# Recurrent outputs with tokens on partitions, attention outputs in column tiles, and mixer steps dealt out by load

## The edit

In the recurrence the three transposes of a unit become four (the scale is transposed too), the padded copy `kb` goes, and the output product has its operands exchanged, so that tokens lie on partitions. The scratch holds tokens by features. Batch 0's rows of it and the first three weights are loaded while the recurrence ends, into buffers that both parts share.

In the second part the input is transposed on TensorE, 18 transposes for each batch. The two heads of a pair share one output bank, each in a column half, with the values as the stationary operand; the pair is copied, transposed back and scaled. The gates are computed in three parts over three steps, GpSimd's splitting of the channel weights waits for the first gates and goes in pieces of 512 columns. Projections of the second pair and of the second halves come later and one at a time, 33 steps take the place of 34, and the mixer's turns are dealt out by an estimate of each step's load. The identity products of the residual are 256 columns wide instead of 320.

```diff
 def turn(a):
     for x in (KEY, BVEC, AVEC):
-        m = tr(o[:, x, :], pack1[...], ident[0:R, 0:R])
+        tr(o[:, x, :], pack1[...], ident[0:R, 0:R])
+    m = tr(o[:, 3, :], scale[0:R, a % PS, :], ident[0:R, 0:R])
...
 def outputs(y):
-    for j in range(nh):
-        mm(o, head(0, j), rvmat[:, y % RING, j, :], start=(j == 0), stop=False)
     for c in range(CPB):
         q = slice(c * C, (c + 1) * C)
-        mm(o[:, q], snt[0:R, y % 2, c, 0:R], pack2[0:R, y // B % P2, b, REC, q], start=False, stop=False)
+        mm(o[q, 0:R], pack2[0:R, y % P2, REC, q], snt[0:R, y % 2, c, 0:R], start=True, stop=False, ...)
     for j in range(nh):
-        m = mm(o, head(1, j), rumat[:, y % 2, j, :], start=False, stop=(j == nh - 1))
+        mm(o[:, j * D:(j + 1) * D], rvmat[:, y % RING, j, :], kbc[:, y % RING, 0, j * D:(j + 1) * D], ...)
+    for j in range(nh):
+        m = mm(o[:, j * D:(j + 1) * D], rumat[:, y % 2, j, :], kbc[:, y % RING, 1, j * D:(j + 1) * D], ...)
...
+if k == NUNIT - 2:                                   # SyncE, in the recurrence
+    for i in range(3):
+        for p0, rows, w in weight_rows(wqkvg, i):
+            sp.dma_start(wraw[p0:p0 + rows, i, :], w).then_inc(wraw_in[i], 16)
+if k == NUNIT + 1:
+    ...
+    load_x(sp, x_dram, 0, xin, x_in)
...
-NSTEP, ATT = 34, 6
+NSTEP, ATT = 33, 5
...
 def mlp_turns(j):
-    n = 2 * PIECES + 2
-    return range(j * n // NSTEP, (j + 1) * n // NSTEP)
+    total = sum(attention_load(i) for i in range(NSTEP)) + 17 * TURNS
+    def turns_till(j):
+        if j == NSTEP:
+            return TURNS
+        return min(TURNS, max(0, round((total * j / NSTEP - sum(attention_load(i) for i in range(j))) / 17)))
+    done = [max(turns_till(i) for i in range(k + 1)) for k in (j, j + 1)]
+    return range(done[0], done[1])
...
+def turn_x(a, h, i):                                 # TensorE; ScalarE copies, VectorE subtracts
+    for w in range(NBLK // 2):
+        m = tr(o[:, w * P:(w + 1) * P], xin[:, h * (NBLK // 2) + w, i * P:(i + 1) * P], ident[:, :])
...
-def attend(a, n):
+def attend(a, k):
     for j in range(u + 1):
-        m = mm(o[:, 0:HD], probt[:, n % 2, j * P:(j + 1) * P], val[:, j, e * HD:(e + 1) * HD], ...)
+        for el in range(2):
+            e = 2 * pair + el
+            m = mm(o[el * HD:(el + 1) * HD, 0:P], val[:, j, e * HD:(e + 1) * HD], probt[:, el, j * P:(j + 1) * P], ...)
+def turn_back(a, k):
+    tr(o[:, 0:P], oraw[:, k % 2, :], ident[:, :])
...
 for n in range(W_QKV, len(WPARTS)):                  # GpSimd
+    if n == W_O:
+        pool.wait_ge(gated, 1)
     pool.wait_ge(w_sem[n], 16 * len(WPARTS[n][1]))
-    nc.gpsimd.tensor_copy(d[:, 0, :], staged(n))
-    nc.gpsimd.tensor_tensor(d[:, 1, :], staged(n), f(d[:, 0, :]), ALU.subtract)
+    for q in pieces(n):
+        nc.gpsimd.tensor_copy(d[:, 0, q], staged(n)[:, q])
+        m = nc.gpsimd.tensor_tensor(d[:, 1, q], staged(n)[:, q], f(d[:, 0, q]), ALU.subtract)
...
-if j == 6:
-    gates(a)
+if n in (1, 2, 3):
+    gates(a, n - 1)
```

More of the change, by code:

```diff
@@ L308, in _ @@
                     sp.wait_ge(free_v, v_pos["Y", y] + 1)
-                    sp.dma_start(xt_dram[b, H0[g] * D:H0[g] * D + R, u * P:(u + 1) * P], ystage[0:R, y % 3, :])\
+                    sp.dma_start(x_dram[b, u * P:(u + 1) * P, H0[g] * D:H0[g] * D + R], ystage[:, y % 3, 0:R])\
                       .then_inc(y_out[y % 3], 16)
+                if k >= 0 and live(k + 3):
+                    load_values(k + 3)
+                if k == NUNIT - 2:
[3 more added lines that the diff above has]
+                if k == NUNIT + 1:
+                    last = NUNIT - B
+                    for i in range(3):
+                        sp.wait_ge(y_out[i], ((last - i) // 3 + 1) * 16)
+                    load_x(sp, x_dram, 0, xin, x_in)
                 if k > 0 and (k + 1) % (G * B) == 0 and k + 1 < NUNIT:
@@ L776, with mixers @@
 VW = NX + NE
-def mixers(nc, sems, xt_dram, wqkvg_d, wo_d, wt1_d, wt2_d, wc1_d, wc2_d, consts, out):
-    id_d, eye3_d, neg_d, lower_d = consts
+def mixers(nc, sems, shared, x_dram, wqkvg_d, wo_d, wt1_d, wt2_d, wc1_d, wc2_d, consts, out):
+    eyes_d, neg_d, lower_d = consts
+    ident, probs, xin, wt, x_in, wraw_in = shared
     NU = NBLK * NE
@@ L795, in t_parts, with x_fills, qk_fills, v_fills @@
         return [(j, min(j + 4, w)) for j in range(0, w, 4)]
-    def mlp_turns(j):
-        n = 2 * PIECES + 2
-        return range(j * n // NSTEP, (j + 1) * n // NSTEP)
-    def late_turn(n):
-        return aunit(n - 2)[1] if PAIRU + 1 <= n - 2 < NU and n % 2 else None
+    def x_fills(j):
+        return [(j, i) for i in range(3)] if j < 2 else []
+    def qk_fills(j):
+        at = {2: ("q", 0, 0), 3: ("k", 0, 0), ATT - 1: ("q", 0, 1), ATT + 1: ("k", 0, 1),
+              ATT + 6: ("q", 1, 0), ATT + 10: ("k", 1, 0), ATT + 12: ("q", 1, 1), ATT + 14: ("k", 1, 1)}
+        return [at[j]] if j in at else []
+    def v_fills(j):
+        return {3: [0, 1], ATT - 1: [2, 3], ATT: [4, 5]}.get(j, [])
+    def attention_load(j):
+        n, load = j - ATT, 12 * len(qk_fills(j)) + 8 * len(v_fills(j)) + 3 * len(x_fills(j))
+        for k in (n, n + 1):
+            load += aunit(k)[1] + 1 if 0 <= k < NU else 0
+        if out_pair(n) is not None:
+            load += 1.5 * (aunit(2 * out_pair(n))[1] + 1)
+        return load + 22 * len(tokens_in_turns(1, n)) + (15 if j == NSTEP - 1 else 0)
+    TURNS = 2 * PIECES + 2
+    def mlp_turns(j):
+        total = sum(attention_load(i) for i in range(NSTEP)) + 17 * TURNS
[5 more added lines that the diff above has]
+        return range(done[0], done[1])
+    def late_turn(n):
+        u = (n - PAIRU) // 2 - 2
+        return u if n % 2 == 0 and 0 <= u < NBLK else None
+    def out_pair(n):
+        k = n // 2 - 1
+        return k if n % 2 == 0 and 0 <= k < NU // 2 else None
+    def back_pair(n):
+        k = n // 2 - 1
+        return k if n % 2 and 0 <= k < NU // 2 else None
+    def tokens_in_turns(a, n):
+        return [k for k in range(2) if n == (PAIRU + 3 if a and k == 0 else NU + 2)]
     fills = []
@@ L811, in mixers @@
             n = j - ATT
-            if a < B and 0 <= n + 1 < NU and n + 1 != PAIRU:
+            if a < B and 0 <= n + 1 < NU:
                 fills.append(("s", a, n + 1))
@@ L820, in mixers @@
             if a < B:
-                if n + 1 == PAIRU:
-                    fills.append(("s", a, n + 1))
+                fills += [("x", a, h, i) for h, i in x_fills(j)]
                 if late_turn(n) is not None:
                     fills.append(("ot", a, late_turn(n)))
[L825 to L830, removed]
+                fills += [("qk", a, x, pair, h) for x, pair, h in qk_fills(j)]
+                fills += [("v", a, w) for w in v_fills(j)]
+                if out_pair(n) is not None:
+                    fills.append(("o", a, out_pair(n)))
+                if back_pair(n) is not None:
+                    fills.append(("bk", a, back_pair(n)))
                 if 0 <= n < NU:
                     fills += [("t", a, n, i) for i in range(len(t_parts(n)))]
[L833 to L837, removed]
+                fills += [("G", a, k) for k in tokens_in_turns(a, n)]
+                if j == NSTEP - 1:
                     fills += [("h", a, k) for k in range(2)]
@@ L926, in mixers @@
         chain = sem("mchain")
-        gate_in, gate_exp = sem("gate_in"), sem("gate_exp")
+        gate_in, gate_exp, gated = sem("gate_in"), sem("gate_exp"), sem("gated")
         y_out = [sem(f"my_out{i}") for i in range(2)]
         block = ctx.enter_context(nc.Block())
[L931 to L938, removed]
+        WPARTS = [(wqkv[:, :, i, :], weight_rows(wqkvg_d, i)) for i in range(3)]
+        WPARTS += [(wo[:, :, i, :], weight_rows(wo_d, i)) for i in range(2)]
+        WPARTS += [(wc1[:, :, i, :], weight_rows(wc1_d, i)) for i in range(3)]
         WPARTS += [(wc2[:, :, i:i + 4, :].rearrange("p n a b -> p n (a b)"),
@@ L941, in mixers @@
         W_QKV, W_O, W_C1, W_C2 = 3, 5, 8, 11
-        w_sem = [sem(f"w_in{i}") for i in range(len(WPARTS))]
+        w_sem = wraw_in + [sem(f"w_in{i}") for i in range(W_QKV, len(WPARTS))]
         def staged(n):
-            to = val if n == 2 else (wt1, wt2)[(n if n < 2 else n - 1) % 2]
-            return to[:, :, :].rearrange("p a b -> p (a b)")[:, 0:math.prod(WPARTS[n][0].shape[2:])]
+            at = n * WN if n < W_QKV else (n - W_QKV) % 2 * NBLK * DTOK
+            return wt[:, at:at + math.prod(WPARTS[n][0].shape[2:])]
         def hi_lo(a, b):
@@ L958, in _ @@
         def _(sp):
[L959 to L964, removed]
             def load_w(n):
@@ L1055, in scores @@
                 if u % (NBLK // 2) == 0 and n % 2 == 0:
-                    freed(("qk", a, "k", pair, u // (NBLK // 2)))
+                    for x in "qk":
+                        freed(("qk", a, x, pair, u // (NBLK // 2)))
                 q = qs[:, e % 2, u * P:(u + 1) * P]
@@ L1148, in channels_out @@
                     th = slice(j * P, (j + 1) * P)
```

(77 more changed lines are left out.)

301 lines of the change are left out of this document (140 added, 161 removed).

## The computation

```python
for t in range(S):                                   # 1: recurrence, per batch and head
    y[t] = r[t] @ state
    Sa = state @ a[t]
    state = state * w[t][None, :] - outer(Sa, b[t]) + outer(v[t], k[t])
x = y.transpose(0, 2, 1, 3).reshape(4, 768, 320)
for e in range(4):                                   # 2: four causal attentions, width 64, top 2 gated
    a = softmax(mask(scale * (x @ wq[e]) @ (x @ wk[e]).T))
    out += gate[:, :, e] * (a @ (x @ wv[e]) @ wo[e])
x = out
u = x + (relu(x.T @ w_tok1) @ w_tok2).T              # 3: mixers over tokens (256) and channels (1536)
return u + relu(u @ w_ch1) @ w_ch2
```

## Where the time went without the edit

| what | value |
|---|---|
| time, median of 3 | 1426.06 us (1425.6 to 1430.52) |
| the profiled execution: its time, its span | 1431.22 us, 1429.4 us |
| busy: TensorE, its weight loads, VectorE, ScalarE, GpSimd | 90%, 77%, 50%, 34%, 23% |
| 120 to 660 us (recurrence): TensorE busy | 119.5 to 119.6 us of every 120, granted clock 1.00 |
| 700 to 710, and 710 to 723 us: TensorE busy, granted clock | 3.97 and 0.42 us, 0.50 and 0.50 |
| 740 to 760 us: TensorE, VectorE, GpSimd busy | 3.43, 19.04 and 15.71 us |
| 840 to 1000, 1000 to 1160, 1160 to 1320 us: TensorE busy | 150.1, 149.7, 150.4 us of 160 |
| 850 to 1320 us: transposes of probabilities | 246 in 38.6 us of TensorE |
| 720 to 820 us: GpSimd's splitting of the channel weights | 8.2 us copies and 19.0 us subtractions |

### One profiled run, no edit

One profiled execution on the slowest core, in us unless ns is written; L12 is line 12 of the kernel. 1 busy time (PEld: TensorE's weight loads), 2 busy tenths in 40 slices (PEclk: granted clock), 3 DMA queues, 4 the chain that ended last, 5 costly groups with the idle time before them and its releaser, 6 DMA issues.

```text
span 1429.4 us, 28988 instructions
## 1 busy us (share of the span) xinstructions
PE 1280.6 (90%) x11000; PEld 1094.6 (77%) x11000; DVE 710.7 (50%) x1957; ACT 483.8 (34%) x1394; POOL 335.6 (23%) x546
## 2 busy tenths in 40 slices
PE   1289999999999999999647889999999999999999
PEld 0167777777777777778546778989888988889898
DVE  6765665555555544444267624553344424555211
ACT  5243333333333332222143423332434324333211
POOL 4246727537537426200071000000000000000000
PEclk9999999999999999999777899999999999999999
DMA  7554263272362341310241010000100000000000
GB/s 145 145 106 92 77 135 80 68 149 62 91 131 56 77 91 31 77 35 15 70 147 51 1 34 1 10 10 1 43 8 3 11 26 18 10 1 10 10 10 19
DMA packets 115633, 77.15 MB, mean 54 GB/s; under 512 B 80818, under 2 KB 105514, under 8 KB 115498
## 3 DMA queue, kind: packets, MB, share of 16 engines
q1 hardware_dynamic: 115498, 75.29, 21.8%
HBM read 61.10 MB, written 14.16 MB: 53 GB/s over the span
## 4 chain that ended last, share of the span: by engine, by line
PE 37%; DVE 8%; ACT 4%; issue 1%; DMA 0%; SPq 0%; ACTq 0%; DVEq 0%
PE bank L954 18%; PE ybank L954 9%; PE bank L1084 4%; DVE qks L1347 2%; ACT qks L1224 2%; PE bank L1073 2%; PE sbank L1062 2%; DVE mx L1376 1%; PE sbank L1063 1%; ACT prob L1237 1%; DVE h L1390 1%; ACT h L1244 1%; DVE xts L1336 0%; DMA val<-in_wqkvg 0%; DVE probt L1435 0%
## 5 line engine op out<-in xcount | busy, mean ns | idle before, releaser
L954 PE MATMUL bank<-us,wc 128*128 128x256 f32 x1152 | 160.1, 294 | 4.3 <-DVE qks L1347 4.3
L954 PEld LDWEIGHTS bank<-us,wc 128*128 128x128 f32 x1152 | 150.0, 198 | 5.8 <-DVE qks L1347 4.7
L954 PE MATMUL ybank<-wc,h 128*128 128x320 f32 x864 | 147.2, 318 | 0.0
L954 PEld LDWEIGHTS ybank<-wc,h 128*128 128x128 f32 x864 | 132.7, 194 | 0.2
L1390 DVE SCALAR_TENSOR_TENSOR h<-bank,h 128x512 fp32r<-128x512 f32 x72 | 49.5, 692 | 151.7 <-ACT h L1244 151.6
L1084 PE MATMUL bank<-val,probt 128*128 128x64 f32 x672 | 90.7, 277 | 30.1 <-DVE probt L1435 16.3
L1237 ACT ACTIVATE prob<-sbank,nm 128x128 f32<-128x128 f32 (+5 forms) x84 | 53.4, 636 | 188.4 <-DVE nm L1377 188.4
L1084 PEld LDWEIGHTS bank<-val,probt 128*128 128x128 f32 x672 | 85.8, 198 | 35.1 <-issue 23.8
L696 DVE SCALAR_TENSOR_TENSOR stt<-cbank,total,bd 120x120 f32<-120x120 f32 (+1 forms) x216 | 70.0, 324 | 60.8 <-PE cbank L479 57.3
L324 POOL TENSOR_TENSOR amask<-pack,hm 120x384 f32<-120x384 f32 (+1 forms) x72 | 54.6, 760 | 183.5 <-PE rot L424 183.5
L479 PEld LDWEIGHTS cbank<-stt,phi 120*120 120x120 f32 (+1 forms) x408 | 55.1, 172 | 54.2 <-DVE stt L696 46.0
(11 more groups left out here) (149 smaller groups left out, 2869.3 us busy)
## 6 DMA issues: line engine op xcount, KB each, us to landing
pack<-in_em SPq DMA_DIRECT2D x12, 720.0 KB, 6.5
pack<-in_em SPq DMA_DIRECT2D x18, 480.0 KB, 4.6
rmask<-in_rz SPq DMA_DIRECT2D x48, 180.0 KB, 2.7
vtok<-in_vn SPq DMA_DIRECT2D x6, 640.0 KB, 7.2
out<-yst SPq DMA_DIRECT2D x24, 160.0 KB, 1.9
invs<-in_ident SPq DMA_DIRECT2D x6, 512.0 KB, 7.0
inv_scratch<-invs SPq DMA_DIRECT2D x6, 512.0 KB, 2.7
prob<-xt_scratch SPq DMA_DIRECT2D x4, 768.0 KB, 4.9
```

The costliest lines, as they stand in the source:

```text
L954: m = nc.tensor.matmul(o, l, rr, start=first and n == 0, stop=last and n == len(pairs) - 1)
```

## Forecast, written ahead of the run

The prediction took TensorE to bound the recurrence, waits the stretch around 700 to 760 us, then TensorE with pauses. Savings of 11 + 8 + 14 - 4 + 20 = 49 us gave 1377 us, range 1345 to 1405.

## Timing with the edit

The changed kernel takes 1415.38 us, median of 20 executions (1401.28 to 1431.64), against 1428.11 us before (1421.48 to 1442.56). That is 12.7 us less by the medians, where 49 us were forecast. The profiled execution took 1415.18 us, its span is 1413.3 us.

What follows compares the result with a forecast made beforehand.

Steps and rivals of the forecast that it cites:

- an even dealing, which should halve the 10 us of pauses: Second part's batches: dealing the mixer's turns by load, with narrower residual products, gives about 6 us a batch in three batches.
- 20 us in three batches: Second part: shorter attention products, more transposes, narrower residual products and the dealing by load together save 20 us.
- Attention products ... I take 100: Second part: with 64-column weights an attention product takes 100 ns in place of 134, about 6 us a batch.
- 11 us: Recurrence: cheaper chunk and head products, less a fourth transpose, save 0.15 us for each of 72 units.
- 8 us: Second part's start: the weights' 7.0 us of DMA and part of the splitting leave the chain, saving 8 us.
- 14 us: Second part's start: gates spread out and ahead of GpSimd no longer hold the chain from 740.1 to 756.5 us, saving 14 us.
- less 4 for GpSimd later: Batch 0's remaining attention shares its time with 27 us of GpSimd's splitting, which costs perhaps 4 us again.

## Looking back

### Why the prediction was wrong

The direction was right, the size was not: forecast were 1377 us and a saving of 49 us, measured 1415 us and about 13. The main cause of the measured outcome is a gain of 17.6 us at the start of the second part (11 to 18 by the traces of the other kernels) that stands nearly alone, because two other gains were lost: in the mixed batches (the three whose attention runs beside another batch's channel mixer) to score products placed close behind the key projections that they read, and in the recurrence to TensorE's clock. With three score products of a batch moved behind the mixer's turns the mixed batches fell from 171.5, 170.4 and 170.7 us to 164.7, 165.1 and 165.4; with the recurrence's per-head products widened as well, from 40 columns to 120 or 80, the clock stayed at 2.4 GHz there and the kernel took 1392.44 us.

- The step that failed most: "an even dealing, which should halve the 10 us of pauses", with the rest 20 us in three batches. The batches became 6.6 us longer. The pauses rose from 10.3 to 14.5 us in the second of them, though TensorE's work fell by 4.3 us. The prediction took the dealing by what it evens out and did not follow which projection each score waits for. The old kernel delayed the first score of the second pair behind the mixer's turns; the change took that out. ScalarE's four copies and VectorE's four subtractions of a key projection, about 4 us, were then nearly bare, and TensorE stood for 4.05 us. The dealing by load made it worse, as it left that projection's step without a turn: with the turns in equal numbers again, and nothing else undone, this pause was 2.79 us, all pauses 12.4 us, and the three batches took 8.1 us less.
- "Attention products ... I take 100" ns: they took 70 in place of 134, so this gain was undersized, 11 us a batch in place of 6. The Trainium skill, page "TensorEngine Tiling (Array Packing)", sections "Theoretical Speedup" and "Key Properties", says that two column tiles of 64 work independently, up to twice as fast; the trace agrees with 1.9 times. The new transposes took 5.6 us a batch in place of 5.
- "11 us" in the recurrence: at full clock it was more, 3.0 us for each block of 12 units and 18 us in all, by other terms than forecast. The head products saved nothing (146 to 149 ns an instruction in place of 128 forecast; before they had 144 and 152, and the forecast started from the 152 alone), the 32-column chunk products saved 0.46 us a unit where 0.1 was forecast (50 ns, from 107), and the transpose cost 0.26 us in place of 0.16. But only 4.4 us were there at the last output. One stretch of 24 us at 1.2 GHz inside the recurrence cost 10.5 us of it; in two kernels with the same recurrence whose profiled execution has no such stretch, the last output came 17 us ahead of before. With the recurrence's part of the change alone, the median was 1428.77 us against 1429.28, no gain to speak of; with the head products widened there, 1415.85 us. The prediction priced each instruction and took the clock of the rows before for granted. Why narrower products lower the clock stays open.
- "8 us" for the loads at the second part's start: the first projection's copy came 12.6 us after the recurrence's last output in place of 21.5, so 8.9 us. Right.
- "14 us" for the gates, less 4 for GpSimd later: with the gates in one step and GpSimd unhindered again, batch 0 took 8 to 10 us longer. Right, net.
- What is left of the shortfall, some 13 us by the medians, was not tested by itself. In the profiled execution of the last kernel (three scores moved and head products widened), 42 us shorter than that of before, the start gave 17.6 us and the recurrence 13.3, about as forecast or more; the three mixed batches gave 10.4 us in place of 20. TensorE's pauses there are 10.9 to 11.8 us a batch, more than the 10 us before and not half of them: one of 3.2 us behind an exponential and one of 2.1 us behind a projection's subtractions are the longest.

### What to carry to other kernels

When an operation moves in a software pipeline, list what each consumer waits for and what stands between the two on the engine in question; an exception in the order that looks arbitrary may be there to hide a drain. A price per instruction, read from rows at full clock, holds only as long as the clock does: after a change to the mix of a dense stretch, look at its granted clock first, and compare several executions, since their mean clock explains most of the spread. VectorE work on SBUF beside GpSimd's large operations should be moved away from them or GpSimd's pieces made short: here single gate operations took 1.2 to 3.0 us beside them, and 0.2 to 0.3 us otherwise.

### What the runs showed of the hardware

TensorE's clock can fall inside a stretch in which the engine hardly pauses: it went from 2.4 to 1.2 GHz at 483 us for 23.9 us, after 5 us with 0.26 us of pauses, as the second of a block's four units of two heads was put out. It does not in every execution: of five profiled kernels with per-head products of 40 columns three show such stretches and two none. With 80 or 120 columns the clock stayed at 2.4 GHz in both profiled kernels, and the mean clocks were higher: with the recurrence's part of the change alone 0.964 to 0.966 (four executions) against 0.941 to 0.966 (ten), with the whole change and the moved scores 0.968 to 0.972 (four) against 0.951 to 0.955 (six). The block of 12 units that would take 101.4 us then takes 102.1, where a block with such a stretch takes 111.9. The wide kernels ran on another chip than the narrow ones; the kernel before showed about the same clocks on both. The Trainium skill, page "TensorE: Matmul & The Clock Gate", Part 1, describes a gate of two levels that follows how busy TensorE has lately been. The trace agrees on the two levels, and the pauses alone would not have told of this fall.

Fewer columns made a product with 128-column weights hardly faster: from 200 to 400 us, at full clock, 40 columns took 144 to 148 ns an instruction, 80 or 120 columns 142 to 160, and 128 columns had taken 145 to 152. With 32-column weights in four column tiles a product took 49 ns.

VectorE operations with two inputs could last as long as the GpSimd operation beside them: three gate operations of 0.2 to 0.3 us took 1.91, 2.95 and 2.57 us, each until within 0.15 us of the end of a GpSimd subtraction of 2.9 us.
